# Attention pairs with PE's steps in another order, and the splits of q, k and the weights moved between engines

**Profiler page.** The page is one execution under the profiler, slowest core; times in us unless marked ns, Lnnn a source line. Parts: engine busy times, 40 slices in busy tenths (PEclk is TensorE's granted clock), DMA queues, the critical chain, the costliest instruction groups (busy, mean ns, idle before and its releaser), DMA issues. The chain is left out here.

```text
span 831.5 us, 15711 instructions
## 1 busy us (share of the span) xinstructions
PE 734.3 (88%) x4201; PEld 607.0 (73%) x4202; DVE 479.3 (58%) x1154; ACT 384.1 (46%) x822; POOL 262.5 (32%) x240
## 2 busy tenths in 40 slices
PE   3798998989997899999999997199999989999981
PEld 2677777777776688888888875078888878888871
DVE  3888878888773667575766663635431155244213
ACT  2577777878772223223232441145433265445225
POOL 1667767677654222222213151000100001011002
PEclk9899999999999999999999998599999999999996
DMA  6453544435400030000000021557161048162500
GB/s 155 122 136 96 131 115 121 135 99 128 113 17 15 1 115 15 24 25 13 25 13 25 13 80 74 182 200 267 65 218 50 37 179 296 38 242 82 204 21 9
DMA packets 33956, 80.97 MB, mean 97 GB/s; under 512 B 4785, under 2 KB 8881, under 8 KB 33905
## 3 DMA queue, kind: packets, MB, share of 16 engines
q1 hardware_dynamic: 29808, 69.58, 27.3%
q0 software_dynamic: 3520, 9.74, 3.1%
q10 hardware_dynamic: 576, 1.06, 0.3%
HBM read 68.51 MB, written 13.69 MB: 99 GB/s over the span
## 5 line engine op out<-in xcount | busy, mean ns | idle before, releaser
L1336 POOL DMA_INDIRECT out<-moe_y,moe_token x25 | 28.4, 1138 | 276.7 <-ACT moe_y L1365 276.2
L299 ACT CAST att_pt_hi<-att_t_ps 128x512 fp32r<-128x512 f32 (+2 forms) x128 | 58.3, 482 | 56.8 <-PE att_t_ps L521 49.3
L1422 DVE TENSOR_TENSOR moe_ht_lo<-moe_ht_ps,moe_ht_hi 128x1024 fp32r<-128x1024 f32 x25 | 30.6, 1222 | 88.7 <-ACT moe_ht_hi L1359 88.7
L381 DVE TENSOR_REDUCE att_neg_max<-att_s_ps 128x1 f32<-128x512 f32 (+3 forms) x112 | 58.4, 545 | 35.0 <-PE att_s_ps L497 21.2
L1502 PE MATMUL moe_h_ps<-w_hi,moe_x_hi 128*128 x168 | 69.0, 410 | 4.3 <-DVE moe_x_lo L1418 2.2
L1533 PE MATMUL moe_y_ps<-w_hi,moe_ht_hi 128*128 x168 | 68.8, 409 | 2.2 <-DVE moe_ht_lo L1422 2.2
L388 DVE TENSOR_TENSOR att_pt_lo<-att_t_ps,att_pt_hi 128x512 fp32r<-128x512 f32 (+2 forms) x128 | 66.8, 541 | 1.8 <-ACT att_pt_hi L299 1.4
L530 PE MATMUL att_o_hi<-att_pt_hi,att_v_hi 128*64 128x320 f32 (+2 forms) x160 | 48.5, 303 | 21.6 <-DVE att_pt_lo L388 21.6
L1502 PE MATMUL moe_h_ps<-w_lo,moe_x_hi 128*128 x168 | 67.1, 399 | 0.0
L1533 PE MATMUL moe_y_ps<-w_lo,moe_ht_hi 128*128 x168 | 67.0, 399 | 0.0
L1502 PE MATMUL moe_h_ps<-w_hi,moe_x_lo 128*128 x168 | 66.9, 398 | 0.0
(11 more groups left out here) (237 smaller groups left out, 1981.6 us busy)
## 6 DMA issues: line engine op xcount, KB each, us to landing
w_raw<-in_w SPq DMA_DIRECT2D x64, 512.0 KB, 5.7
att_k_raw<-in_kT SPq DMA_DIRECT2D x32, 288.0 KB, 4.0
att_q_raw<-in_qT SPq DMA_DIRECT2D x32, 288.0 KB, 4.1
moe_x_row<-routed SPq DMA_DIRECT2D x25, 258.0 KB, 2.9
att_v_raw<-in_v SPq DMA_DIRECT2D x32, 160.0 KB, 3.0
att_w_raw<-in_w_in SPq DMA_DIRECT2D x8, 256.0 KB, 3.6
att_w_raw<-in_w_out SPq DMA_DIRECT2D x8, 256.0 KB, 3.1
routed<-ffn_padding SPq DMA_DIRECT2D x4, 258.0 KB, 3.6
```

Source lines behind the costliest of these rows:

```text
L299: done = nc.scalar.copy(dst(pt_hi), src)
L381: done = v.tensor_reduce(neg_max[:, b, c:c + 1], score[u][:, c0:c0 + min(P * (i + 1), SEQ)], AX_X, ALU.max, negate=True)
L1422: v.tensor_tensor(ht_lo[:, :], ht_ps[:, :], ht_hi[:, :].bitcast(F32), ALU.subtract).then_inc(ht_lo_ready, 1)
```

**Old kernel.**

- median of 3 runs: 832.93 us (830.0 to 833.29)
- the profiled execution's own time: 833.32 us
- its span in the profile: 831.5 us
- busy PE / DVE / ACT / POOL: 734.3 / 479.3 / 384.1 / 262.5 us
- 140 to 160 us (attention): PE / DVE / ACT / POOL of 20 us: 16.90 / 17.00 / 14.73 / 14.61 us
- 180 to 200 us (attention): the same: 18.02 / 15.67 / 16.46 / 13.47 us
- granted clock in both: 1.00

**Computes.**

```python
def _attn_ref(q, k, v):                      # q, k, v: 4 batches, 8 heads, 576 tokens, 64 wide
    scores = scale * np.matmul(q, k.transpose(0, 1, 3, 2))      # scale = 1/8
    scores = np.where(mask, scores, -1e9)    # causal in blocks of 64
    scores = scores - np.max(scores, axis=-1, keepdims=True)
    attn = np.exp(scores)
    attn = attn / (np.sum(attn, axis=-1, keepdims=True) + 1e-09)
    return np.matmul(attn, v)
...
def reference(**kwargs):
    attn_out = _attn_ref(**attn_kwargs)
    x = np.ascontiguousarray(attn_out.transpose(0, 2, 1, 3)).reshape(B * S, H * D)   # 2304 x 512
    x = _moe_ref(x=x, **moe_kwargs)          # x @ w_in, SoLU, layer norm, @ w_out (1024 wide)
    return _moe2_ref(x=x, **moe2_kwargs)     # one of 8 experts for each token, relu between two products
```

**Change tried.** In each of the six steps PE now transposes first, then makes the scores, then the product with v. The transposes' banks and waits follow: L1 comes before the spread of the inverses (B), and that spread waits for the low part of C. The factor 1/8 moves from q (a DVE pass in place over the loaded q) into the split of k: ACT multiplies as it makes k's high part, and DVE makes k's low part (POOL did). DVE makes its low parts of M1 and L0 earlier in its series. The cast of the weights' high part goes from DVE to POOL. In the experts the last slots read their table entries inside the branch that uses them, and one entry earlier.

```diff
--- before.py
+++ after.py
@@ -91,12 +91,12 @@
         score = {u: s_ps[:, 512 * s_bank[u]:512 * s_bank[u] + (SEQ if u == "D" else 512)] for u in UNITS}
         d_tail = s_ps[0:HD, 3 * 512 + HD:3 * 512 + HD + P]
         inv_tail = s_ps[:, 3 * 512 + 3 * HD:3 * 512 + 3 * HD + P]
-        t_place = {"L0": 0, "M0": 1, "D": 2, "C": 3, "B": 4, "L1": 5, "M1": 6}
+        t_place = {"L0": 0, "M0": 1, "D": 2, "C": 3, "L1": 4, "B": 5, "M1": 6}
 
         q_in, k_in, w_dma, g_in = sem("q_in"), sem("k_in"), sem("w_dma"), sem("g_in")
         v_in = [sem("v_in_0"), sem("v_in_1")]
         consts = sem("consts")
-        q_scaled, q_high, k_high = sem("q_scaled"), sem("q_high"), sem("k_high")
+        q_high, k_high = sem("q_high"), sem("k_high")
         v_high = sem("v_high")
         q_split, k_split = sem("q_split"), sem("k_split")
         v_split = [sem("v_split_0"), sem("v_split_1")]
@@ -166,14 +166,14 @@
 
             def pair(p, b, chunk):
                 if has(p + 2):
-                    sp.wait_ge(k_split, p + 2)
-                    load_heads(k_raw, kT, p + 2, k_in)
+                    sp.wait_ge(q_split, p + 2)
+                    load_heads(q_raw, qT, p + 2, q_in)
                 if has(p + 1):
                     sp.wait_ge(v_split[0], p + 1)
                     load_v(0, p + 1)
                 if has(p + 2):
-                    sp.wait_ge(q_split, p + 2)
-                    load_heads(q_raw, qT, p + 2, q_in)
+                    sp.wait_ge(k_split, p + 2)
+                    load_heads(k_raw, kT, p + 2, k_in)
                     sp.wait_ge(w_lo, p + 1)
                     load_w(chunk, b)
                 if has(p + 1):
@@ -221,11 +221,6 @@
                             base=MASK_BLOCK - 1, pattern=[[-1, P]],
                             channel_multiplier=MASK_BLOCK).then_inc(consts, 1)
 
-            def low_k(i, b):
-                pool.wait_ge(k_high, i + 1)
-                g.tensor_tensor(k_lo[:, b], k_raw[:, :].rearrange("p (h s) -> p h s", h=2),
-                                k_hi[:, b].bitcast(F32), ALU.subtract).then_inc(k_split, 1)
-
             def low_q(i, b):
                 pool.wait_ge(q_high, i + 1)
                 g.tensor_tensor(q_st[HD:P, b], q_raw[HD:P, :].rearrange("p (h s) -> p h s", h=2),
@@ -240,13 +235,12 @@
                 pool.wait_ge(v_high, 2 * i + h + 1)
                 g.tensor_tensor(v_lo[:, h], raw, v_hi[:, h].bitcast(F32), ALU.subtract).then_inc(v_split[h], 1)
 
-            def low_weights(i, b, lo, c):
+            def split_weights(i, b, hi, lo, c, loaded):
+                wait_alone(pool, *loaded, walked)
+                g.tensor_copy(hi[:, bass.ds(c, 1), :], w_raw[:, b:b + 1, :]).then_inc(w_hi, 1)
                 pool.wait_ge(w_hi, i + 1)
-                g.tensor_tensor(lo[:, bass.ds(c, 1), :], w_raw[:, b:b + 1, :], win_or_out(lo)[:, bass.ds(c, 1), :].bitcast(F32),
+                g.tensor_tensor(lo[:, bass.ds(c, 1), :], w_raw[:, b:b + 1, :], hi[:, bass.ds(c, 1), :].bitcast(F32),
                                 ALU.subtract).then_inc(w_lo, 1)
-
-            def win_or_out(lo):
-                return win_hi if lo is win_lo else wout_hi
 
             def widen(p, b):
                 if not is_first(p):
@@ -254,29 +248,29 @@
                 wait_alone(pool, inverted, p + 1, walked)
                 g.tensor_copy(inv_wide[:, :, :], row_inv[:, b, 0:8].unsqueeze(2).broadcast_to([P, 8, HD])).then_inc(widened, 1)
 
-            def pair(p, b, lo, c):
+            def pair(p, b, *weights):
                 if has(p + 1):
-                    low_k(p + 1, 1 - b)
-                split_v(0, p)
-                if has(p + 1):
-                    pool.wait_ge(v_split[0], p + 1)
+                    if not is_first(p):
+                        pool.wait_ge(v_split[1], p)
                     low_q(p + 1, 1 - b)
                     pool.wait_ge(q_split, p + 2)
+                split_v(0, p)
                 if not is_first(p):
                     widen(p - 1, 1 - b)
-                low_weights(p, b, lo, c)
+                split_weights(p, b, *weights)
                 split_v(1, p)
 
-            pair(0, 0, win_lo, 0)
-            pair(1, 1, win_lo, 1)
+            pair(0, 0, win_hi, win_lo, 0, (w_dma, 16))
+            pair(1, 1, win_hi, win_lo, 1, (w_dma, 32))
             with pool.Fori(1, FC // 2) as t:
                 for b in (0, 1):
-                    pair(2 * t + b, b, win_lo, 2 * t + b)
+                    pair(2 * t + b, b, win_hi, win_lo, 2 * t + b, (w_dma, 16 * (2 * t + b + 1)))
             with pool.Fori(FC // 2, FC - 1) as t:
                 for b in (0, 1):
-                    pair(2 * t + b, b, wout_lo, 2 * t + b - FC)
-            pair(LAST - 1, 0, wout_lo, FC - 2)
-            pair(LAST, 1, wout_lo, FC - 1)
+                    c = 2 * t + b - FC
+                    pair(2 * t + b, b, wout_hi, wout_lo, c, (g_scaled, c + 1))
+            pair(LAST - 1, 0, wout_hi, wout_lo, FC - 2, (g_scaled, FC - 1))
+            pair(LAST, 1, wout_hi, wout_lo, FC - 1, (g_scaled, FC))
             widen(LAST, 1)
 
         @block.scalar
@@ -294,6 +288,8 @@
                 done.then_inc(exped[u], 1)
 
             def high(u, p, b):
+                if u in "DC" and not is_first(p):
+                    act.wait_ge(pv_hi[1] if u == "D" else pv_lo[1], p)
                 act.wait_ge(turned[u], p + 1)
                 for src, dst in moves(u, b):
                     done = nc.scalar.copy(dst(pt_hi), src)
@@ -310,7 +306,7 @@
 
             def high_k(i, b):
                 act.wait_ge(k_in, 32 * (i + 1))
-                nc.scalar.copy(k_hi[:, b], k_raw[:, :].rearrange("p (h s) -> p h s", h=2)).then_inc(k_high, 1)
+                nc.scalar.mul(k_hi[:, b], k_raw[:, :].rearrange("p (h s) -> p h s", h=2), HD ** -0.5).then_inc(k_high, 1)
 
             def scale_weights(p, b, c):
                 act.wait_ge(w_dma, 16 * (p + 1))
@@ -327,6 +323,8 @@
                 exps("D", p, b)
                 if back:
                     copy_lo(0, p - 1)
+                if has(p + 1):
+                    high_k(p + 1, 1 - b)
                 high("M0", p, b)
                 exps("C", p, b)
                 if c is not None:
@@ -341,12 +339,9 @@
                     copy_lo(1, p - 1)
                 high("L1", p, b)
                 exps("L0", p + 1, 1 - b)
-                if has(p + 2):
-                    high_k(p + 2, b)
 
             high_k(0, 0)
             exps("L0", 0, 0)
-            high_k(1, 1)
             act.wait_ge(g_in, 16)
             pair(0, 0)
             pair(1, 1)
@@ -388,17 +383,14 @@
                     done = v.tensor_tensor(dst(pt_lo), src, dst(pt_hi).bitcast(F32), ALU.subtract)
                 done.then_inc(lo_ready[u], 1)
 
-            def scale_q(i):
+            def high_q(i, b):
                 dve.wait_ge(q_in, 32 * (i + 1))
-                v.tensor_scalar(q_raw[:, :], q_raw[:, :], HD ** -0.5, None, ALU.mult).then_inc(q_scaled, 1)
-
-            def high_q(i, b):
-                dve.wait_ge(q_scaled, i + 1)
                 v.tensor_copy(q_st[:, b], q_raw[:, :].rearrange("p (h s) -> p h s", h=2)).then_inc(q_high, 1)
 
-            def high_weights(hi, c, b, sem_in, value):
-                dve.wait_ge(sem_in, value)
-                v.tensor_copy(hi[:, bass.ds(c, 1), :], w_raw[:, b:b + 1, :]).then_inc(w_hi, 1)
+            def low_k(i, b):
+                dve.wait_ge(k_high, i + 1)
+                v.scalar_tensor_tensor(out=k_lo[:, b], in0=k_raw[:, :].rearrange("p (h s) -> p h s", h=2), scalar=HD ** -0.5,
+                                       in1=k_hi[:, b].bitcast(F32), op0=ALU.mult, op1=ALU.subtract).then_inc(k_split, 1)
 
             def invert(p, b):
 
@@ -420,51 +412,44 @@
                     done = v.tensor_tensor(x, inv_tail[HD * h:HD * h + HD, HD * h:HD * h + HD], x, ALU.mult)
                 done.then_inc(out_scaled, 1)
 
-            def pair(p, b, weights):
+            def pair(p, b):
                 back = not is_first(p)
                 row_max("D", p, b)
-                if has(p + 1):
-                    scale_q(p + 1)
                 if back:
                     low("M1", p - 1, 1 - b)
-                row_max("C", p, b)
                 if has(p + 1):
                     high_q(p + 1, 1 - b)
+                row_max("C", p, b)
+                low("L0", p, b)
                 if back:
                     invert(p - 1, 1 - b)
-                low("L0", p, b)
                 row_max("L1", p, b)
                 low("M0", p, b)
-                high_weights(*weights)
+                if has(p + 1):
+                    low_k(p + 1, 1 - b)
                 row_max("M1", p, b)
                 low("D", p, b)
                 row_max("L0", p + 1, 1 - b)
                 low("C", p, b)
+                low("L1", p, b)
                 if back:
                     scale_out(p - 1, 1 - b)
                 row_max("M0", p + 1, 1 - b)
-                low("L1", p, b)
-
-            scale_q(0)
+
```

(56 more changed lines are left out.)

**Estimate beforehand.** Attention's loop between PE and VectorE was taken as the bound: 17.5 us a pair against 14.81 adds 39 us over some 14.5 pairs, less perhaps 2 at the start, 833 + 37 = 870; predicted 868 us, range 850 to 881.

**Effect.** Change in run time: +8.2%.

| | before | after |
|---|---|---|
| median, same chip | 832.61 us | 901.99 us (897.47 to 903.46, 4 runs) |
| ratio, 95% interval | | 1.0824, 1.0783 to 1.0864 |
| the profiled execution's own time / its span | 833.32 / 831.5 us | 897.47 / 895.6 us |
| first product of the dense layer starts at | 262.3 us | 331.8 us |

The kernel became slower by 69 us, in the forecast direction but beyond the range. All of it is in attention: the dense layer starts 69.5 us later, and what follows takes 569.2 us before and 563.8 after.

A forecast was written before the change was run, and what follows sets the result against it.

The forecast's parts named there:

- the chain: Attention, each step: transpose and score, row maximum, low part, next transpose; a closed loop of 2.55 us, five times a pair.
- The pieces behind the spread: Attention, end of a pair: spread and product 1.45 us, then the last transpose, score and product 2.3 us.
- The rival that it named: Attention: bank waits hide, 1.65 us of gaps close, PE alone sets the pair at 13.15 us, ending at 808; faster 0.07.
- the step: Attention: one round of the closed chain, transpose and score, row maximum, low part and hand-overs, claimed at 2.55 us.
- The 0.95 us: Attention, each step on PE: the claimed time of transpose and score together.
- 13.75: Attention, us a pair: five steps at 12.75, plus 1.0 for unit D's longer score and its tail.
- The start: Start of the kernel: perhaps 2 us gained because q's scaling is gone.
- the prediction's own sum, 870: Whole kernel: 833 plus 37 us; the likeliest time was put at 868.
- 0.8 us of VectorE's series a pair: Attention, VectorE: q's scaling (1.51 us) and weight cast (some 0.7) go, k's low part (1.4) comes; about 0.8 us saved.

**Why the forecast had the direction right and the size wrong.**

**The main cause.** The change made the loss by PE's order together with VectorE's. With PE's order alone on top of the old kernel the time was 936.48 us, in one run; with the moved splits alone (PE's old order back in the changed kernel) it was 829.65 us against 833.73; and with the changed kernel's PE order kept, but VectorE making each low part before the row maximum of the step instead of behind it, it was 839.66 us instead of 901.99. So the 69 us come from a closed chain, and 62 of them (those of the lower clock, below, among them) go when one link is taken out: a transpose opens the step, the score follows it, VectorE takes that score's row maximum and only then makes the low part that frees the bank for the next step's transpose. In the trace of the changed kernel that chain is: transpose of M0 at 157.03, row maximum of C at 158.34, low part of L0 at 158.95, done at 159.63, transpose of D at 159.78, and so five times a pair. PE's waits for low parts grew by 48.9 us over the execution (28.9 to 77.8). In the old order PE made the score and the product first, and the low part was ready when the transpose came.

**Right: the chain, and which waits it makes.** The prediction said that the product with v fills the wait but no longer hides it, and that the spread would wait for the low part of C. In the changed kernel the transposes of M0, D, C and L1 wait 0.5 to 1.2 us each, and the spread 1.47 us. The pieces behind the spread were also as said: spread and product 1.44 us (1.45 said), the last transpose, score and product 2.25 us (2.3 said). The rival that it named, that the waits hide behind the products and PE alone sets the pair at 13.15 us, did not come about: the five waits make 4.9 us a pair.

**Too small: the step.** The prediction made each step of the chain 2.55 us: 0.95 for transpose and score, 0.69 for the row maximum, 0.68 for the low part, some 0.25 for the hand-overs (these add up to 2.57). The 0.95 us was the shortest of the transposes with their scores. Steps measured 2.75, 2.79, 3.05 and 2.62 us, and the one with unit D 3.58 us, 14.79 us in the place of 13.75. The first of them, 2.75 us, is 1.31 to the start of the row maximum, 0.61 to that of the low part, 0.68 for the low part and 0.15 to the next transpose. The term that was mis-sized is the 0.95: from the start of a transpose to the row maximum it was 1.31, 1.29, 1.36 and 1.18 us. Most of the other transposes with their scores are longer, and the last matmul of a score ends some 0.2 us after PE's next instruction starts. The 3.05 us also has the low part of D, which is two instructions (0.87 us from 164.60 to 165.47). So a pair at full clock takes 18.48 us, not 17.5, and over 14.5 pairs that is some 14 us of the 34 us that were missing.

**Left out: PE's clock.** The prediction's sum priced the waits at their length and put what they do to PE's clock at nothing. With extra matmuls in these waits, the chain unchanged, the time fell from 901.99 to 887.12 us: 14.9 us of the loss were matmuls at the lower of the two levels. In the changed kernel the granted clock was 0.52 from 148.1 to 151.6 us, about the 1.2 GHz level, after waits of 1.17 and 1.47 us. Eight of thirteen pairs held such a stretch and took 19.8 to 21.2 us instead of 18.45, 13.4 us more in all. With the extra matmuls the clock was 1.00 and each pair took 18.45. In the kernel before, waits of 1.45 and 0.20 us a pair left it at 1.00, and so did waits of 0.61, 0.88 and 0.57 us with the low parts first. Why five of the thirteen pairs kept the full clock with the same waits, no run shows. The Trainium skill, "TensorE: Matmul & The Clock Gate", section "A second HAM failure mode: psum-queue depth-cycling", says of another kernel that short idle times between groups of matmuls were frequent enough for the clock to swing between the two levels; this trace agrees, and the 14.9 us are what it cost here.

**The start.** The prediction took 2 us off because q's scaling is gone there. In the changed kernel PE's first score starts 0.8 us earlier, at 12.27 us instead of 13.06. With the moved splits alone the first spread came 3.8 us earlier, and in the changed kernel 7.2 us later (51.50 against 44.30 us), so that the first pairs had lost the gain by then; what the term was worth by itself is not settled. With the step (14 us), the clock (15 us) and the 1.2 us that the first score fell short, some 30 of the 34 us between 868 and 902 have a place. Two more lie between the prediction's own sum, 870, and the 868 that it named; the rest was not split up.

**Off the path, and why the moved splits brought so little.** Taking q's scaling and the weight cast off VectorE and putting the low part of k there was counted as 0.8 us of VectorE's series a pair. By themselves the moved splits left the pair at 14.89 us (14.81 before); the 4 us that they gained, 829.65 against 833.73, come at the start. In that kernel VectorE's first step of the inverses, 0.16 us before, took 1.66 us, because POOL's low part of q now ran in that moment, and the low part of k (1.47 us) came ahead of a score that waits for it. On top of PE's new order they did count, 902 against 936 us, because with the old splits VectorE's work for q and the inverses stands in the closed chain: the wait of M0's transpose was 2.12 us with q's scaling ahead of its low part and 1.17 us without, and that of D's 1.51 us with the cast of q ahead of its low part and 0.57 us without.

**Not settled.** The 6 us by which low parts first still lose to the kernel before were not taken apart. In that trace 0.61, 0.88 and 0.57 us of waits are left a pair. That of C's transpose ends with a low part that stands behind the first step of the inverses, 1.67 us there; that of L1's with one behind the low part of k, 1.45 us; that of M1's with one for which VectorE itself waited 0.74 us for ScalarE. ScalarE's new waits before the high parts of D and C were not tried by themselves, since without them tiles would be overwritten that the products still read. In the changed kernel they last 2.0 and 0.5 us a pair, but the two high parts are done at 162.67 and 165.07 us, before VectorE turns to their low parts at 164.60 and 167.41, so that they do not set the chain there.

**What to carry to other kernels.**

When two in-order engines hand work to each other, the order on one can't be judged alone: for each wait that is moved earlier, look at what the other engine does just before it signals, and whether that waits in turn for work of the same step. Pull the item that frees a bank ahead of the item that needs the newest result. Price many short waits on PE twice, by their length and by the clock that they may cost, and price each step of the chain by its own rows, not all of them by the shortest.

**What the runs showed of the hardware.**

The changed kernel's PE ran at about half clock (0.52 from 148.1 to 151.6 us) for some 3.5 us, once nearly twice as long, in eight of thirteen pairs, although no single wait in these pairs was longer than 1.47 us. With matmuls in the waits whose results nobody reads, the granted clock of attention was 1.00.

A very small VectorE instruction can take ten times its time beside POOL. The addition over 9 columns of the inverses took 0.16 us before, 0.76 us in the changed kernel and 1.66 us with PE's old order put back in it; each time it was long it ended with POOL's low part of q. The other way round, POOL's cast of the weights took 1.74 us in the changed kernel and 0.61 us with PE's old order. VectorE's and POOL's timeline of the changed kernel:
```profile
159.55 0.76 DVE L399 TENSOR_SCALAR att_row_inv<-att_row_sum 128x9 f32<-128x9 f32 x1
```
```profile
157.63 2.65 POOL L226 TENSOR_TENSOR att_q_st<-att_q_raw,att_q_st 64x1152 fp32r<-64x1152 f32 x1 [10.74 <-DVE att_q_st L388]
...
162.42 1.74 POOL L240 CAST w_hi<-att_w_raw 128x512 f32 x1
```
The addition ends at 160.31 us and POOL's low part of q at 160.28. The cast starts beside VectorE's low part of k (162.34 to 163.69 us) and ends 0.47 us after it. The Trainium skill, "SBUF — State Buffer", section "Who interferes with whom", says that VectorE's second pair of ports is GpSimd's too and is an exclusive lock: a VectorE instruction that uses this pair contends with GpSimd's, and in the two-port modes the one issued first holds the pair to its end while the other is blocked. Both ends agree with that.
